# Layer one's macro tiles cut from 256 to 224 token slots

## The edit

Layer one's macro tile holds 224 slots. The slots of an expert begin 32 later: rows 0 to 31 of its first tile stay empty. The thresholds by which rest tiles are counted and the start value of the slot scan are shifted by this. The up matmuls, the Relu eviction and the low part work on columns 32 to 255; the down matmuls still read all 256 slots of hT, so GpSimd fills the first 128 columns of hT_hi and hT_lo with zeros once, and TensorE waits for that ahead of the first down product. Layer two keeps its 384 slots (its pad is 0).

```diff
@@ -32,10 +32,11 @@
     MASK = 2.0 ** 64
     SCALE = float(D) ** -0.5
 
-    MTS = (2, 3)
+    MTS, CAPS = (2, 3), (224, 384)
+    PADS = [most * P - cap for most, cap in zip(MTS, CAPS)]
     MTX = max(MTS)
     TWX = MTX * P
-    TMAX1, TMAX2 = (MT * NX + most * (N // P - MT) for most, MT in zip((1, 2), MTS))
+    TMAX1, TMAX2 = (MT * NX + most * -(-(N - cap) // P) for most, MT, cap in zip((1, 2), MTS, CAPS))
     LG = 4
     NA = 4
     TINY = 2.0 ** -126
@@ -109,7 +110,7 @@
 
         r_exp = sb("r_exp", [P, NT, NX])
         r_n, r_tl, r_off = (sb(f"r_{n}", [P, NX]) for n in ("n", "tl", "off"))
-        r_run, r_tbx = sb("r_run", [P, 1 + NX * NT]), sb("r_tbx", [P, 1 + NX])
+        r_run, r_tbx = sb("r_run", [P, 1 + NX * NT]), sb("r_tbx", [P, 2, 1 + NX])
         r_ssq, r_nrm, r_mx, r_mx2, r_d12, r_e2, r_s = (
             sb(f"r_{n}", [P, NT]) for n in ("ssq", "nrm", "mx", "mx2", "d12", "e2", "s"))
         r_at, r_in = sb("r_at", [P, 2, NT], i32), sb("r_in", [P, 2, NT], i32)
@@ -188,7 +189,7 @@
         pv_ps, o_ev, x_part = sem("pv_ps"), sem("o_ev"), sem("x_part")
         inv_a, inv_b = sem("inv_a"), sem("inv_b")
         rx_even, rx_odd, lg_ps, lg_ev = (sem(n) for n in ("rx_even", "rx_odd", "lg_ps", "lg_ev"))
-        iota_ready = sem("iota_ready")
+        iota_ready, h_clear = sem("iota_ready"), sem("h_clear")
         x_out = sem("x_out")
         rx_ps, rx_sq, logit_ps = sem("rx_ps"), sem("rx_sq"), sem("logit_ps")
         rt_act, rt_pe = sem("rt_act"), sem("rt_pe")
@@ -339,11 +340,12 @@
             g.memset(sched[:], 0)
             g.memset(gate_w[:, :, 2 * NX:], 0.0)
             g.memset(r_run[:, 0:1], 0.0)
-            g.memset(r_tbx[:, 0:1], 0.0)
+            for L, pad in enumerate(PADS):
+                g.memset(r_tbx[:, L, 0:1], pad / P)
             g.iota(iota_down[:], [[-1, NX]], base=NX, channel_multiplier=0, allow_small_or_imprecise_dtypes=True)
             g.iota(token_id[:].rearrange("p (b c) -> p b c", b=B), [[S, B], [1, QC]], base=0,
                    channel_multiplier=QC, allow_small_or_imprecise_dtypes=True)
-            g.iota(thresholds[:], [[0, 2], [P, NT]], base=0, channel_multiplier=0,
+            g.iota(thresholds[:], [[PADS[0] - PADS[1], 2], [P, NT]], base=-PADS[0], channel_multiplier=0,
                    allow_small_or_imprecise_dtypes=True).then_inc(k_zero, 1)
             pool.wait_ge(k_zero, 1)
             for L, MT in enumerate(MTS):
@@ -449,6 +451,9 @@
             wait(score_ps, STEPS * PAIRS)
             slot_iotas()
             wait(x_out, 16 * B)
+            wait(act_step, 3 * QC)
+            for rows in (hT_hi, hT_lo):
+                g.memset(rows[:, :, 0:max(PADS)].bitcast(f32), 0.0).then_inc(h_clear, 1)
             experts(0, x_dram, x2_dram)
             slot_iotas()
             wait(filled, 16)
@@ -585,7 +590,7 @@
             a.activation(r_exp[:], r_shift[:], ACT.Exp).then_inc(rt_act, 1)
             def experts(L):
                 s, MT = LS[L], MTS[L]
-                TW, FC = MT * P, 4 // MT
+                TW, FC, PAD = MT * P, 4 // MT, PADS[L]
 
                 def high(ps_sem, count, dst, bank, done):
                     act.wait_ge(ps_sem, count)
@@ -612,8 +617,8 @@
                         split(E + 1, *range(FC * i, FC * (i + 1)))
                         n = KF // FC * e + i
                         act.wait_ge(s["up_ps"], n + 1)
-                        a.activation(hT_hi[:, FC * i:FC * (i + 1), 0:TW],
-                                     ps[:, n % UP_BANKS, 0:FC * TW].rearrange("p (k n) -> p k n", n=TW),
+                        a.activation(hT_hi[:, FC * i:FC * (i + 1), PAD:TW],
+                                     ps[:, n % UP_BANKS, 0:FC * TW].rearrange("p (k n) -> p k n", n=TW)[:, :, PAD:],
                                      ACT.Relu).then_inc(s["up_hi"], 1)
                     for h in range(MT):
                         if e + 1 < NX:
@@ -876,8 +881,8 @@
                 link(v_.tensor_tensor(r_cmp[:], r_n[:].unsqueeze(2).to_broadcast([P, NX, NT]),
                                       thresholds[:, L, :].unsqueeze(1).to_broadcast([P, NX, NT]), ALU.is_gt))
                 link(v_.tensor_reduce(r_tl[:], r_cmp[:], AX.X, ALU.add))
-                link(v_.tensor_tensor_scan(r_tbx[:, 1:1 + NX], r_tl[:], macros[:, L, :], 0.0, ALU.add, ALU.add))
-                link(v_.scalar_tensor_tensor(out=r_off[:], in0=r_tbx[:, 0:NX], scalar=float(P), in1=excl[:, :, 0],
+                link(v_.tensor_tensor_scan(r_tbx[:, L, 1:1 + NX], r_tl[:], macros[:, L, :], PADS[L] / P, ALU.add, ALU.add))
+                link(v_.scalar_tensor_tensor(out=r_off[:], in0=r_tbx[:, L, 0:NX], scalar=float(P), in1=excl[:, :, 0],
                                              op0=ALU.mult, op1=ALU.subtract))
                 link(v_.tensor_tensor(r_slot[:], r_slot[:], r_off[:].unsqueeze(1).to_broadcast([P, NT, NX]), ALU.add))
                 link(v_.tensor_tensor(r_prod[:, 0:L + 1].rearrange("p i t e -> p i (t e)"),
@@ -946,9 +951,9 @@
                         n = KF // FC * e + i
                         dve.wait_ge(s["up_hi"], n + 1)
                         chunks = slice(FC * i, FC * (i + 1))
-                        v_.scalar_tensor_tensor(out=hT_lo[:, chunks, 0:TW],
-                                                in0=ps[:, n % UP_BANKS, 0:FC * TW].rearrange("p (k n) -> p k n", n=TW),
-                                                scalar=0.0, in1=hT_hi[:, chunks, 0:TW].bitcast(f32), op0=ALU.max,
+                        v_.scalar_tensor_tensor(out=hT_lo[:, chunks, PAD:TW],
+                                                in0=ps[:, n % UP_BANKS, 0:FC * TW].rearrange("p (k n) -> p k n", n=TW)[:, :, PAD:],
+                                                scalar=0.0, in1=hT_hi[:, chunks, PAD:TW].bitcast(f32), op0=ALU.max,
                                                 op1=ALU.subtract).then_inc(s["up_lo"], 1)
                     for h in range(2):
                         if e + 1 < NX:
@@ -1267,10 +1272,12 @@
                             f = slice(fc * P, (fc + 1) * P)
                             for kk in range(KD):
                                 for m, (w_, x_) in enumerate(((w_hi, xTm_hi), (w_hi, xTm_lo), (w_lo, xTm_hi))):
-                                    last = te.matmul(ps[:, n % UP_BANKS, j * TW:(j + 1) * TW], w_[par][:, kk, f],
-                                                     x_[:, kk, 0:TW], start=(kk == 0 and m == 0), stop=(kk == KD - 1 and m == 2))
+                                    last = te.matmul(ps[:, n % UP_BANKS, j * TW + PAD:(j + 1) * TW], w_[par][:, kk, f],
+                                                     x_[:, kk, PAD:TW], start=(kk == 0 and m == 0), stop=(kk == KD - 1 and m == 2))
                         last.then_inc(s["up_ps"], 1)
                     weights_ready(E, NCH)
+                    if E == 0:
+                        pe.wait_ge(h_clear, 2)
                     for h in range(MT):
                         g = MT * e + h
                         if g >= 2:
```

## The computation

```python
# attention: batch 2, heads 8, seq 768, head_dim 64; a query sees the keys of its own hash bucket
x = attn_out.transpose(0, 2, 1, 3).reshape(1536, 512)

# layer one
expert_idx = np.argmax(logits, axis=1)
for e in range(E):
    mask = expert_idx == e
    h = np.maximum(x[mask] @ w1[e], 0.0)
    out[mask] = gate_w[mask, None] * (h @ w2[e])

# layer two: the same with the two best experts of each token, added
for e in range(E):
    for k in range(2):
        mask = top2[:, k] == e
        h = np.maximum(x[mask] @ w1[e], 0.0)
        out[mask] += top2_w[mask, k, None] * (h @ w2[e])
```

## The kernel as it stood

| what | before |
|---|---|
| median of 3 runs | 881.65 us (878.98 to 882.38) |
| the profiled execution's own time | 878.45 us |
| its span in the trace | 876.4 us |
| TensorE (PE) matmuls busy | 810.4 us, 92% |
| VectorE / ScalarE / GpSimd busy | 505.7 / 419.3 / 253.9 us |
| chain that ended last, PE | 86% of the span |
| chain, down products (L1252) / up products (L1270) | 28% / 24% of the span |
| mean granted clock of TensorE | 0.976 of full speed |

### Profiler output for the unedited kernel

How to read it: one execution, slowest core, us unless ns; L and a number is a source line. 1 busy time by engine, 2 the same in 40 slices (tenths; PEclk the granted TensorE clock), 3 DMA queues, 4 the chain that set the end, 5 groups by cost and what they waited for, 6 DMA issues and landing times.

```text
span 876.4 us, 12888 instructions
## 1 busy us (share of the span) xinstructions
PE 810.4 (92%) x4715; PEld 654.8 (75%) x4715; DVE 505.7 (58%) x857; ACT 419.3 (48%) x683; POOL 253.9 (29%) x253
## 2 busy tenths in 40 slices
PE   4799999999997789999999838999999999999996
PEld 2566666566564769999999738879799897989795
DVE  4778778777867656666665265335164462536221
ACT  4667777678787334555454024234153351525110
POOL 2000000000002413344443206445465473536231
PEclk9999999999999799999999978999999999999999
DMA  5523322030104566677675505536274583445110
GB/s 178 188 73 120 134 86 97 25 146 26 25 2 139 183 216 228 229 239 241 215 239 188 186 28 156 172 85 218 74 240 144 180 254 106 129 166 165 50 38 36
DMA packets 50041, 123.64 MB, mean 141 GB/s; under 512 B 10338, under 2 KB 12386, under 8 KB 49713
## 3 DMA queue, kind: packets, MB, share of 16 engines
q1 hardware_dynamic: 35488, 87.21, 30.4%
q0 software_dynamic: 12032, 29.02, 10.1%
q10 hardware_dynamic: 2448, 6.46, 2.0%
HBM read 109.34 MB, written 17.92 MB: 145 GB/s over the span
## 4 chain that ended last, share of the span: by engine, by line
PE 86%; DVE 6%; DMA 3%; ACT 2%; issue 2%; POOL 1%; SPq 0%; ACTq 0%; POOLq 0%; DVEq 0%
PE ps L1252 28%; PE ps L1270 24%; PE ps L1079 9%; PE ps L1102 8%; PE ps L1088 7%; PE ps L1296 3%; PE ps L1224 2%; PE ps L1069 2%; PE ps L1115 2%; DMA raw<-in_moe_w 1%; DVE row_low L738 1%; PE ps L1194 1%; PE ps L1166 1%; DMA x_sb<-x_tokens 1%; DMA xm<-x_tokens,ids 0%
## 5 line engine op out<-in xcount | busy, mean ns | idle before, releaser
L604 ACT ACTIVATE w_hi<-raw 128x1024 fp32r<-128x1024 f32 x120 | 125.3, 1055 | 99.2 <-PE ps L1252 76.2
L939 DVE TENSOR_TENSOR w_lo<-raw,w_hi 128x1024 fp32r<-128x1024 f32 x120 | 145.7, 1225 | 40.9 <-ACT w_hi L604 40.4
L1270 PE MATMUL ps<-xTm_hi,w_hi 128*128 128x256 f32 (+1 forms) x512 | 158.5, 309 | 3.4 <-ACT xTm_hi L592 3.0
L1270 PE MATMUL ps<-xTm_hi,w_lo 128*128 128x256 f32 (+1 forms) x512 | 158.2, 309 | 0.0
L1270 PE MATMUL ps<-xTm_lo,w_hi 128*128 128x256 f32 (+1 forms) x512 | 158.2, 309 | 0.0
L1252 PE MATMUL ps<-w_hi,hT_hi 128*128 128x512 f32 x320 | 129.0, 403 | 3.3 <-DVE hT_lo L949 3.2
L1252 PE MATMUL ps<-w_hi,hT_lo 128*128 128x512 f32 x320 | 126.0, 394 | 0.0
L1252 PE MATMUL ps<-w_lo,hT_hi 128*128 128x512 f32 x320 | 125.5, 392 | 0.0
L738 DVE TENSOR_REDUCE row_low<-ps 128x1 f32<-128x768 f32 x96 | 91.7, 955 | 45.3 <-PE ps L1079 44.6
L1079 PEld LDWEIGHTS ps<-K,Q 128*128 128x128 f32 (+1 forms) x384 | 67.4, 196 | 63.6 <-issue 34.7
L481 ACT ACTIVATE probs<-ps,exp_in 128x768 f32<-128x768 f32 x96 | 95.2, 991 | 22.4 <-DVE exp_in L742 21.3
(11 more groups left out here) (217 smaller groups left out, 1093.2 us busy)
## 6 DMA issues: line engine op xcount, KB each, us to landing
raw<-in_moe_w SPq DMA_DIRECT2D x128, 512.0 KB, 4.7
rows_K<-in_k SPq DMA_DIRECT2D x8, 768.0 KB, 4.3
rows_Q<-in_q SPq DMA_DIRECT2D x8, 768.0 KB, 5.8
v<-in_v SPq DMA_DIRECT2D x8, 384.0 KB, 3.4
out<-xr ACTq DMA_DIRECT2D x1, 3072.0 KB, 16.4
x_tokens<-x_sb ACTq DMA_DIRECT2D x2, 1536.0 KB, 5.7
x_sb<-x_tokens SPq DMA_DIRECT2D x12, 256.0 KB, 5.3
K<-row_bits_K SPq DMA_DIRECT2D x24, 24.0 KB
```

The lines of the kernel that those rows point to most:

```text
L604: a.activation(w_hi[E % 2][:, c, :], raw[:, c % RING, :], ACT.Copy).then_inc(split_hi, 1)
L939: v_.tensor_tensor(w_lo[E % 2][:, c, :], raw[:, c % RING, :], w_hi[E % 2][:, c, :].bitcast(f32), ALU.subtract).then_inc(split_lo, 1)
L1270: last = te.matmul(ps[:, n % UP_BANKS, j * TW:(j + 1) * TW], w_[par][:, kk, f], x_[:, kk, 0:TW], start=(kk == 0 and m == 0), stop=(kk == K ...
```

## Forecast, written ahead of the run

The prediction took layer one as bound by TensorE: 881.65 us less 10.3 us from 768 narrower up matmuls gives 871.4 us, with no new rest tile. The range was 869 to 896 us.

## On the chip

Run time went down by 0.54%.

| what | before | after |
|---|---|---|
| median | 881.09 us (4 runs, 878.98 to 882.38) | 875.2 us (4 runs, 872.8 to 878.92) |
| ratio after / before | | 0.9946, 95% interval 0.9922 to 0.997 |
| the profiled execution's own time | 878.45 us | 878.92 us |
| its span in the trace | 876.4 us | 876.8 us |
| TensorE matmuls busy | 810.4 us | 809.7 us |

The change makes the kernel 0.5% faster, between 2.6 and 6.9 us by the interval. That is about half of the 10.3 us that were forecast. The time itself, 875.2 us, lies inside the forecast range of 869 to 896 us, but that range was wide enough to hold no gain at all. The profiled execution of after is the slowest of its four, so whole spans don't show the gain; the stages have to be compared one by one.

The account below looks back on a forecast made before the run.

Parts of the forecast that it names:

- 10.3 us that were forecast: Layer one's up matmuls: 32 columns off each of 768, 768 x 0.0134 = 10.3 us saved.
- 0.106 us for 224 moving columns: Layer one's up matmuls: time of each at 224 columns, against 0.1193 us at 256.
- a line through 256 and 512 columns: Up matmuls: 0.1193 us at 256 columns and 0.2265 at 512 give 0.42 ns a column and 12 ns each.
- the weight load as a risk: Up matmuls: if loading weights sets the pace at 0.119 us, nothing is gained, 881 us; no separate chance given.
- the likeliest case: Whole kernel: the line holds with no new rest tile, 881.65 - 10.3 = 871.4 us.
- what TensorE loses comes off the end: Layer one: TensorE is always busy in two stretches, so its savings shorten the kernel if other engines and weight loads keep up.
- all eight experts: Layer one: the saving counted on 768 up matmuls, 8 experts, 8 blocks of F, 4 of D, 3 products.
- The fills on GpSimd: Two added fills run while GpSimd idles 17.5 us until the slots are known; the first down product waits long after.
- The evictions: Layer one's up products: the shorter evictions are off the path; no size given.
- no rest tile came: Layer one: an expert with 225 to 256 tokens needs one, 13.6 us and its transposes; at least one, 3 in 10.
- the strongest rival: Up matmuls: float32r under 256 columns runs in four passes, 388 ns each, 206 us more, about 1,088 us; 2 in 10.

## Review

### Why the prediction was wrong

**The main cause: the weight load set the pace.** Each up product is a pair of instructions: TensorE loads a 128x128 float32r block of weights as the stationary operand (the weight load), then streams the token slots through it as the moving operand (the matmul). The forecast counted on the matmul alone and gave 0.106 us for 224 moving columns; the product takes 0.1116 us. At the full granted clock no run passed one such block faster than in 0.111 us. At 256 columns the matmul, at 0.1199 us, just covered that, so the trace before showed nothing of it. The proof is in four runs: with 192 columns an expert's 96 up products took 10.70 us and with 128 columns 10.67, against 10.71 with 224; with 224 columns and half of the stationary block they took 9.83 us, and with 128 columns and half of the block 5.76. Of the 0.0134 us a matmul in the forecast 0.0083 came true, or 0.80 us an expert instead of 1.29. This took about 3.9 of the 10.3 us.

In the Trainium skill, "TensorE: Matmul & The Clock Gate", section "LDWEIGHTS (loading the stationary operand)", a load is given as its columns divided by 1.2, in ns: an estimate of 107 ns for 128 columns. The traces agree at the full clock (111 ns as the floor). They do not at half of it, where the same pairs took 213 ns with 128 and with 192 moving columns: the measured load goes with the granted clock, which the formula leaves out.

**The step that failed.** The prediction fitted a line through 256 and 512 columns, 0.42 ns a column plus 12 ns, and read it at 224, below both points. It named the weight load as a risk, but only in the form that it might hold the pace at 0.119 us with no gain, and took the line as the likeliest case. The truth lay between. By the line, matmul and load meet at about 237 columns ((111.6 - 12) / 0.42); the products with half a block, 0.1024 us at 224 columns, put it at about 246 (224 + (111.6 - 102.4) / 0.42). Both are estimates, and no run tried a cap between 224 and 256. By them, a cap of about 240 would have bought what the cap of 224 did.

**The second step that failed: eight experts were counted, six count.** The prediction said that what TensorE loses comes off the end, as long as the other engines and the transfers of weights keep up, since it is busy in every microsecond. It read that in windows from 330 to 362 and from 458 to 490 us, and multiplied by all eight experts.

- In the first expert, from 298 to 327 us, TensorE waits 3.2 us for the low part of the hidden activations, and the chain of work that ended last ran through two transfers of weights from memory of 5.7 and 6.0 us instead of the up products. Where the weights come last, shorter up products only make room for a longer wait. After, it is 5.3 us, and with 192 columns 2.2, so that its length goes by more than the change. From its first up product to the second expert's, the first expert took 29.6 us before and 30.9 after. The granted clock differs too, 0.79 before and 0.58 after from 319 to 327 us; with 192 columns and a clock of 1.00 there it took 26.8 us, so this stretch scatters by more than the change could give.
- In the last expert TensorE had no wait before. After, its up products are done 0.8 us sooner, but its down products wait for the low part, which stands on VectorE behind the split of the next layer's weights, and these come from memory no sooner. From its first up product to the end it took 22.6 us before, and 22.5 with 224 as with 192 columns.
- The six in between took 23.4 us each before and 22.6 to 22.8 after, 140.4 and 135.9 us together. They give 4.5 us.

So the traces give 4.6 us from the second expert to the last, and the measured ratio of 0.9946 (0.9922 to 0.997) is 4.8 us of 881, 2.6 to 6.9. How much the first expert gives or takes back on average is not settled by single traces. Nor is the part of the granted clock in the whole times: in 13 executions of the kernel before its mean lay between 0.967 and 0.978, and they took 882.9 us at the lowest and 875.3 at the highest; the ten with 192 columns lay between 0.969 and 0.974.

**What was right.** The kernel got faster. The fills on GpSimd are free (0.3 us each in a wait of 17 us). The evictions, 448 columns instead of 512, are off the path in the six experts in which the trace shows no wait of TensorE. No expert of layer one has over 224 tokens, so no rest tile came, which was given 7 chances in 10; nothing that the prediction drew on shows the tokens of an expert, so this part is luck. And float32r under 256 columns keeps its single pass: the strongest rival, four passes at 0.388 us and 206 us more, is out; the products took 0.111 to 0.112 us at 224, 192 and 128 columns.

**What stays open.** The floor goes with the columns of the stationary block. In these runs half of the block also means half of the output rows, so that the load, and not the output's width, sets it rests on another row: the placement of the slots, with float16 operands, also has 128 stationary columns and writes 128 rows. Its 12 products took 1.20 us in all and the last of them 0.23, at a granted clock of half, and so they start about (1.20 - 0.23) / 11 = 0.088 us apart, against the 0.213 us of float32r at half the clock. The width of the output alone doesn't make the floor; whether the type of the moving or of the stationary operand does was not taken apart. Windows of the kernel before, then the products:

```profile
288.00:289.30 1.30, 1.20 (x12) 0.99 (x12) 0.84 (x4) 0.54 (x1) 0.00 (x0) 0.50 0.00 0
```

```profile
288.07 1.20 PE L1213 MATMUL ps<-oh_hi,oh_lo 128*128 128x27 f16 x12 [4.50 <-DVE oh_lo L903]
```

### What to carry to other kernels

In this kernel a stream of weight loads and matmuls went at the pace of the slower of the two (0.111 us for the load of 128 float32r columns, whether 224, 192 or 128 moving columns went with it). So a line drawn through wide matmuls may not be read below the narrowest one that the trace has: here 128 stationary columns want about 240 moving ones, by an estimate from the measured paces, and from 224 down fewer saved nothing. What did save below that was a narrower stationary block (9.83 us against 10.71 for 96 products). And before the gain of one expert is multiplied by eight, look in the chain of waits whether each of the eight stands in it, and how much room the other engines have there: here the first waited for its weights already, and the last began to wait as soon as it got shorter.

### What the runs showed of the hardware that was not expected

- The pace of float32r pairs at the full clock, with 128x128 stationary blocks: 0.1199 us at 256 moving columns, 0.1116 at 224, 0.1115 at 192, 0.1111 at 128. With 64 stationary columns it is 0.1024 at 224 and 0.060 at 128.
- The same at half the clock: 0.213 us at 192 and at 128 moving columns with 128x128 blocks; with 64 stationary columns 0.187 at 224.
- In the first expert, from 303 to 311 us, the granted clock was 1.00 in the traces with 256 and 224 columns, 0.80 with 192, 0.50 with 128, and 0.66 with 224 and a half block, though TensorE shows 8.00 of 8.00 us busy in all of these but that of 256 columns (7.59). One trace each; ahead of it, until 303 us, TensorE had been idle part of the time in all of them. With 128 columns the stretch ran at the lower level of 1.2 GHz for its full 8 us and the next 8, though the engine was shown busy throughout; what set the level was not taken apart.
- Layer one stands close to its next limit: with up products of 0.060 us an expert still took 22.7 us, as ScalarE waited for weights 20 times, 25.0 us in all, from 334 to 480 us. With 0.1116 us the last expert already met it.
